# GpSimd's row sums and weight low parts issued as two or three instructions instead of one

## What was changed

Three functions of GpSimd issue each elementwise operation in pieces. `pool_rows` loops over the three groups of the tile's third dimension in both steps; `weight_low` cuts the four chunks of 128 columns in two pairs; `wo_low` cuts 512 columns in two halves. The semaphore is incremented by the last piece alone. The elements computed are the same. `ab_low` is left as it was.

```diff
--- before.py
+++ after.py
@@ -1630,23 +1630,31 @@
             def pool_rows(b, tau, half):
                 t, loaded, count = raw_buffer(b, tau, half)
                 pool.wait_ge(loaded, count)
-                G.tensor_tensor(t[:, :, :, 0:128], t[:, :, :, 0:128], t[:, :, :, 128:256], ALU.add
-                                ).then_inc(s.raw_step, 1)
+
+                for i in range(3):
+                    last = G.tensor_tensor(t[:, :, i, 0:128], t[:, :, i, 0:128], t[:, :, i, 128:256], ALU.add)
+                last.then_inc(s.raw_step, 1)
                 pool.wait_ge(s.raw_step, raw_by_pool(b, tau, half))
-                G.tensor_tensor(t[:, 0, :, 128:256].rearrange("p s (x d) -> p x s d", x=2),
-                                t[:, :, :, 0:D], t[:, :, :, D:2 * D], ALU.add).then_inc(s.raw_by_pool, 1)
+                for i in range(3):
+                    last = G.tensor_tensor(t[:, 0, i, 128:256].rearrange("p (x d) -> p x d", x=2),
+                                           t[:, :, i, 0:D], t[:, :, i, D:2 * D], ALU.add)
+                last.then_inc(s.raw_by_pool, 1)
 
             def weight_low(j):
                 pool.wait_ge(s.w_hi_ready, j + 1)
                 for kind in (WA, WB):
-                    G.tensor_tensor(w_part(w_lo, kind, j), w_part(w_raw, kind, j), w_part(w_hi, kind, j), ALU.subtract
-                                    ).then_inc(s.w_lo_by_pool, 1)
+                    for half in (slice(0, 2), slice(2, 4)):
+                        last = G.tensor_tensor(w_part(w_lo, kind, j)[:, half], w_part(w_raw, kind, j)[:, half],
+                                               w_part(w_hi, kind, j)[:, half], ALU.subtract)
+                    last.then_inc(s.w_lo_by_pool, 1)
 
             def wo_low(g):
                 slot = g % SLOTS
                 pool.wait_ge(s.wo_hi_ready, wo_split(g) + 1)
-                G.tensor_tensor(wo_lo[:, slot, :], wo_raw[:, slot, :], wo_hi[:, slot, :], ALU.subtract
-                                ).then_inc(s.wo_lo_by_pool, 1)
+                for half in (slice(0, 256), slice(256, 512)):
+                    last = G.tensor_tensor(wo_lo[:, slot, half], wo_raw[:, slot, half], wo_hi[:, slot, half],
+                                           ALU.subtract)
+                last.then_inc(s.wo_lo_by_pool, 1)
 
             def ab_low(g):
                 pool.wait_ge(s.ab_hi_ready, g + 1)
```

## The computation

```python
def _attn_ref(q, k, v):                      # q, k, v: (4, 8, 576, 64)
    q_d = q.reshape(B, H, S // 4, 4, D).mean(axis=3)      # k_d, v_d alike: means of 4 rows
    out_up = np.repeat(sm_attn(q_d, k_d, v_d), 4, axis=2)
    mask = np.abs(pos[:, None] - pos[None, :]) < 4
    out_local = softmax(np.where(mask, scale * q @ k.T, -1e9)) @ v
    return out_up + out_local
...
x = attn_out.transpose(0, 2, 1, 3).reshape(2304, 512)
x = (x @ w_a) * (x @ w_b) @ w_out                         # 512 -> 1536 -> 512
h = x @ w_in                                              # 512 -> 1024
solu = h * softmax(h)
return (layernorm(solu) * g_ln) @ w_out2                  # 1024 -> 512
```

## Where the time went without the edit

| | before |
|---|---|
| median of three runs | 832.32 us |
| the profiled execution: its own time | 832.51 us |
| its span in the profile | 830.7 us |
| granted TensorE clock, mean | 0.99 |
| busy: TensorE matmul | 778.3 us (94%) |
| busy: VectorE | 572.0 us (69%) |
| busy: ScalarE | 303.6 us (37%) |
| busy: GpSimd | 178.2 us (21%), 143 instructions |

### Its profile

One profiled execution on the slowest core, in us unless ns is written; L12 is line 12 of the kernel. 1 busy time (PEld: TensorE's weight loads), 2 busy tenths in 40 slices (PEclk: granted clock), 3 DMA queues, 4 the chain that ended last, 5 costly groups with the idle time before them and its releaser, 6 DMA issues. The chain is left out here.

```text
span 830.7 us, 12091 instructions
## 1 busy us (share of the span) xinstructions
PE 778.3 (94%) x4392; PEld 708.6 (85%) x4392; DVE 572.0 (69%) x992; ACT 303.6 (37%) x823; POOL 178.2 (21%) x143
## 2 busy tenths in 40 slices
PE   5879898898999979999999999999999999999997
PEld 4658887788899979989899999999887888888885
DVE  1479899979979786878687787113347676667663
ACT  3453464535263524244243525234322222222221
POOL 3446464408304430012001122111200000000000
PEclk9999899999999999999999999999999999999998
DMA  9988978456677675675554553456111101110110
GB/s 187 224 199 208 251 194 210 153 177 206 219 218 226 223 217 145 170 197 135 143 182 166 171 163 104 130 188 203 51 51 51 51 26 51 52 52 25 51 39 25
DMA packets 94684, 119.12 MB, mean 143 GB/s; under 512 B 17058, under 2 KB 56740, under 8 KB 94626
## 3 DMA queue, kind: packets, MB, share of 16 engines
q1 hardware_dynamic: 79904, 108.85, 46.6%
q10 hardware_dynamic: 14721, 9.51, 4.0%
HBM read 97.49 MB, written 20.84 MB: 142 GB/s over the span
## 5 line engine op out<-in xcount | busy, mean ns | idle before, releaser
L828 PE MATMUL psum<-x_hi,w_hi 128*128 128x384 f32 x576 | 200.1, 347 | 3.6 <-DVE x_lo L1341 3.4
L830 PE MATMUL psum<-x_hi,w_lo 128*128 128x384 f32 x576 | 194.5, 338 | 0.0
L829 PE MATMUL psum<-x_lo,w_hi 128*128 128x384 f32 x576 | 194.3, 337 | 0.0
L828 PEld LDWEIGHTS psum<-x_hi,w_hi 128*128 128x128 f32 x576 | 109.4, 190 | 8.6 <-issue 8.0
L1347 DVE TENSOR_TENSOR ab_f<-psum,a_sb 128x384 f32<-128x384 f32 x72 | 39.9, 554 | 106.1 <-PE psum L830 64.6
L829 PEld LDWEIGHTS psum<-x_lo,w_hi 128*128 128x128 f32 x576 | 109.7, 190 | 0.0
L830 PEld LDWEIGHTS psum<-x_hi,w_lo 128*128 128x128 f32 x576 | 109.3, 190 | 0.0
L828 PE MATMUL psum<-ab_hi,wo_hi 128*128 128x384 f32 x288 | 101.1, 351 | 7.3 <-issue 7.2
L830 PE MATMUL psum<-ab_hi,wo_lo 128*128 128x384 f32 x288 | 97.7, 339 | 0.0
L829 PE MATMUL psum<-ab_lo,wo_hi 128*128 128x384 f32 x288 | 97.7, 339 | 0.0
L1380 DVE TENSOR_TENSOR tmp<-q_u,k_u 128x768 f32<-128x768 f32 x70 | 80.2, 1146 | 0.2
(11 more groups left out here) (144 smaller groups left out, 1348.6 us busy)
## 6 DMA issues: line engine op xcount, KB each, us to landing
wo_hi<-wo_hi_scratch SPq DMA_DIRECT2D x54, 256.0 KB, 2.8
wo_lo<-wo_lo_scratch SPq DMA_DIRECT2D x54, 256.0 KB, 3.1
k_u<-in_k SPq DMA_DIRECT2D x11, 576.0 KB
v_u<-in_v SPq DMA_DIRECT2D x11, 576.0 KB
k_u<-in_k SPq DMA_DIRECT2D x17, 288.0 KB
v_u<-in_v SPq DMA_DIRECT2D x17, 288.0 KB
raw<-in_v SPq DMA_DIRECT2D x8, 576.0 KB, 7.9
raw<-in_q SPq DMA_DIRECT2D x8, 576.0 KB, 9.3
```

What stands on the lines that cost most here:

```text
L828: mm(dst, wh, xh, start=first, stop=False, skip_group_check=not check)
L829: mm(dst, wh, xl, start=False, stop=False, skip_group_check=not check)
L830: last = mm(dst, wl, xh, start=False, stop=end, skip_group_check=not check)
```

## A guess before measuring

TensorE was taken as busy over 90% of the time from 100 us on. VectorE's 13 us loss and 12 us gain cancel to about +1 us, a quarter reaching TensorE: no change, 832.5 us (827.5 to 836.5 in 8 of 10).

## Timing with the edit

The kernel needs nearly the same time, 0.44% less.

| | before | after |
|---|---|---|
| median | 832.32 us (9 runs, 829.85 to 833.63) | 829.02 us (9 runs, 827.08 to 830.25) |
| ratio | | 0.9956, 95% interval 0.9936 to 0.9976 |
| the profiled execution: its time, its span | 832.51, 830.7 us | 829.02, 827.2 us |
| granted TensorE clock, mean, profiled execution | 0.990 | 0.983 |
| busy: TensorE matmul | 778.3 us | 779.8 us |

The account below looks back on a forecast made before the run.

Parts of the forecast that it names:

- GpSimd's own lateness costs nothing: GpSimd against TensorE: no product waits for GpSimd, so slack pays for GpSimd being late.
- VectorE is held up and sometimes let in between two GpSimd instructions: VectorE against GpSimd: each holds the other up, and a boundary between GpSimd instructions lets VectorE in sometimes.
- The fixed part of an instruction, 0.19 us, and 116 more of them, 22 us: GpSimd: about 0.19 us of an instruction does not shrink with size; 116 added ones cost 22 us, nearly all before 380 us.
- The two cancel to about +1 us of VectorE time: VectorE: 13 us lost to added GpSimd time against 12 us saved at new boundaries, about +1 us.
- The cost term: VectorE wants to run in about 0.6 of the 22 us of added GpSimd time, so loses 13 us.
- The gain term: VectorE may wait at a third of 116 new boundaries, gets in at half of those, saves some 0.6 us each: 12 us.
- Only accT carries VectorE's lateness to TensorE: Matmuls of the early tiles: they wait for the local attention's accT, 10.5 us in four waits, where VectorE's delay reaches TensorE.
- A quarter reaches TensorE: VectorE to TensorE: a quarter of the change in VectorE time, about +1 us, reaches TensorE through accT.
- The strongest way to the other side: VectorE let in at nearly every new boundary: delays shrink some 20 us, near 826 us; faster by over 0.5% had chance 0.19.

## Review

### Why the prediction was wrong

The forecast was 832.5 us and no change. Measured was 829.02 us, inside the range of 827.5 to 836.5 us, but with a ratio of 0.9956 (0.9936 to 0.9976), so the kernel is faster, clear of the noise.

The main cause: GpSimd holds VectorE up for the length of one of its instructions, and the 14 subtractions for w_a and w_b in the later blocks of tile 0, cut in two, give VectorE back sooner; its low part of ab (ab_lo), and once its accT, then reach TensorE in time. With only these 14 in two pieces the kernel took 828.54 us against 832.11 us (ratio 0.9949); with only the weights of the earlier blocks in pieces 832.14 us (0.9998); with only the row sums in pieces 833.29 us against 831.76 us (1.0028). The waits of TensorE that this removes stand at 131, 138 and 156 us of the trace before. They sum to 4.1 us before and 5.1 us with only the early pieces, to 0.1 to 0.7 us in all four kernels whose late subtractions for w_a and w_b are cut, and to nothing with GpSimd's reads taken away.

- GpSimd's own lateness costs nothing: right. It was busy 38.8 us more, and TensorE waited 0.5 us for it once. (That no product waits for GpSimd before was misread: one does, 1.1 us near the start, for an instruction that the change doesn't touch.)
- VectorE is held up and sometimes let in between two GpSimd instructions: right, and more often than sometimes. Counting a VectorE instruction as waiting when it had stood for over 0.1 us at a boundary where GpSimd's next instruction followed with no gap, it was let in there 64 times and passed over 11 times after, 18 and 5 before. VectorE's waits above 1 us were 27 before and 2 after.
- The fixed part of an instruction, 0.19 us, and 116 more of them, 22 us: right for the fixed part (the shortest durations give 21 us). The other 18 us of GpSimd's 38.8 us are longer durations than the shortest, which the sum had left out; that they are waits for VectorE at more boundaries is argued. Hardly anything waits for them.
- "The two cancel to about +1 us of VectorE time": this failed. VectorE's busy time fell by 14.7 us. The cost term was the wrong one: 13 us were charged for 22 us more of GpSimd work, as if each added microsecond held VectorE up. A wait mostly ends with the piece in front, so its length follows the length of a piece, and only passing over a boundary adds to it. The gain term, 12 us, was about the size of the fall, but by luck: VectorE stood waiting at 56 of the 116 new boundaries and was let in at 51, where 39 and 19 had been put in, and the fall comes to 0.3 us for each of the 51, where 0.6 had been.
- Only accT carries VectorE's lateness to TensorE: this failed too. The waits for accT went from 12.1 to 11.3 us. Of the 10.5 us in four waits on which the forecast rested, the two longest, 4.8 and 2.1 us, were still 4.6 and 2.1 us with GpSimd's reads taken away, so GpSimd had next to no part in them. Of the three waits that the late pieces do remove, two (0.9 and 1.6 us) stand before products with ab, where the profile gave the releaser as "issue", and one (1.7 us) before accT. The timeline shows the releaser that the list of waits doesn't name: ab_lo ends at 155.60 us, the product begins at 155.71 us. The other two waits of this kind, 2.4 us at 85 us and 2.3 us at 204 us, went too with the whole change but not with these 14 alone, which gained as much.
- "A quarter reaches TensorE", the same everywhere: this failed, though 3.3 us of 14.7 us is near a quarter. Where it acts matters more than how much. The row sums in pieces took 11.3 us off VectorE's busy time and the kernel was slower; the weights in pieces took 7.4 us off, and the late w_a and w_b alone 3.2 us, and each gave all of the gain. With GpSimd's SBUF reads all but taken away (low parts of weights set to zero, sums of one column) 53.6 us of VectorE's busy time bought 8 us. One reason is measured: at 97 us TensorE waits behind ScalarE, which waits for loads of w_out that land at about 89 and 96 us; a lead of 4.4 us at 85 us, and one of 6.4 us with the reads away, was gone there.
- The strongest way to the other side, 826 us if VectorE were let in at nearly every boundary, was the right direction. Its condition came close to true (64 of 75), and the time fell by half as much, as the waits for accT, of which half were to go, hardly changed.

Open: why the row sums in pieces cost 0.28%. Their effect was not split by place, no run told it apart from the chance of where instructions meet, and their runs also had a slightly lower granted clock (mean 0.978 against 0.985). Nor was it tried to take only ab_lo's delay away, so how the gain divides between ab_lo and accT rests on the traces, one for each kernel.

### What to carry to other kernels

Where GpSimd and VectorE both read SBUF, the length of one GpSimd instruction is, most times, the wait it can put on VectorE: cut it where VectorE makes something that TensorE needs soon, and leave it whole elsewhere; here cutting the row sums cost 0.28%. Price such a change by the products that come late behind a held VectorE instruction (look at what ends just before TensorE starts, if the profile says "issue"), not by busy time. And look for the next rendezvous with a load: a lead won before it is not a gain.

### What the runs showed of the hardware

- GpSimd passes straight from one instruction to the next: VectorE, waiting, was let in at 64 of 75 such boundaries after (18 of 23 before). Of the 11 passed over, ten belong to two VectorE instructions that took 4.10 and 4.52 us instead of 0.93; with only the row sums in pieces, ab_lo stood behind three whole subtractions (4.47 us instead of 0.54). What decides it was not found.
- The hold is mutual: a GpSimd subtraction of 256 elements a partition that takes 0.73 us alone took 3.72 us in the kernel after, while VectorE ran four instructions with two SBUF inputs one behind the other, each at its full pace (0.94, 0.54, 0.94 and 0.94 us).
- On GpSimd 256 more elements a partition of a two-input subtraction cost 1253 - 719 = 534 ns, 2.1 ns an element a partition. The Trainium skill, "GPSIMD Engine Reference", section "3.1 Elementwise — side-by-side cycle accounting", has about 2.6 cycles an element for two inputs at 1.2 GHz, an estimate of 2.2 ns; the measured slope is within 5% of it.
- A memset of 512 elements a partition took 0.53 us on GpSimd, and in the kernel with memsets and sums of one column VectorE was hardly held up: its waits over all of the trace sum to 15 us, against 68 us before.
